# An explicit drain of GpSimd ahead of the last expert's three indirect writes

**Profile.** How to read it: one execution, slowest core, us unless ns; L and a number is a source line. 1 busy time by engine, 2 the same in 40 slices (tenths; PEclk the granted TensorE clock), 3 DMA queues, 4 the chain that set the end, 5 groups by cost and what they waited for, 6 DMA issues and landing times.

```text
span 736.5 us, 16224 instructions
## 1 busy us (share of the span) xinstructions
PE 691.3 (94%) x6093; PEld 622.0 (84%) x6094; DVE 438.0 (59%) x945; ACT 265.1 (36%) x600; POOL 177.0 (24%) x191
## 2 busy tenths in 40 slices
PE   5899889889999999999999999798999999999993
PEld 3577777779989999899899898688889989989892
DVE  5689999982216727637457388451656657356350
ACT  5344444461212212221213114232536556355330
POOL 5557776640000010010100102222311321311101
PEclk9899999868999999999999999999999999999998
DMA  9778766832010020020010340207365576475300
GB/s 274 171 192 227 206 184 173 238 100 98 0 44 1 1 43 0 0 43 0 17 26 0 88 184 1 73 0 267 114 244 191 160 252 228 122 252 181 128 15 23
DMA packets 44953, 84.00 MB, mean 114 GB/s; under 512 B 10830, under 2 KB 19024, under 8 KB 44784
## 3 DMA queue, kind: packets, MB, share of 16 engines
q1 hardware_dynamic: 40416, 72.26, 32.5%
q0 software_dynamic: 4496, 11.18, 4.7%
HBM read 73.83 MB, written 11.18 MB: 115 GB/s over the span
## 4 chain that ended last, share of the span: by engine, by line
PE 74%; DVE 12%; issue 5%; DMA 3%; POOL 2%; ACT 2%; DVEq 0%; ACTq 0%; POOLq 0%
PE ps L826 27%; PE ps L899 16%; PE ps L907 14%; PE ps L833 11%; DVE inv_all L1335 2%; DVE w_s L1282 2%; PE ps L699 1%; PE ps L891 1%; DVE x_t L1362 1%; DMA expert_lists<-entry,slot 1%; DVE max_d L1321 1%; PE ps L759 1%; DMA xg<-x_rows,entry_g 1%; DVE pl L1339 1%; DVE pl L1317 1%
## 5 line engine op out<-in xcount | busy, mean ns | idle before, releaser
L826 PE MATMUL ps<-x_s,w_s 128*128 128x384 f32 x1152 | 202.8, 336 | 0.8 <-DVEq L1492 0.8
L826 PEld LDWEIGHTS ps<-x_s,w_s 128*128 128x128 f32 x1152 | 201.9, 189 | 1.6 <-issue 1.2
L899 PE MATMUL ps<-x_s,w_s 128*128 128x256 f32 (+3 forms) x864 | 120.9, 300 | 2.0 <-DVE w_s L1282 1.1
L899 PEld LDWEIGHTS ps<-x_s,w_s 128*128 128x128 f32 x864 | 119.2, 190 | 3.5 <-issue 1.5
L907 PE MATMUL ps<-w_s,h_s 128*128 128x512 f32 x504 | 116.8, 391 | 0.0
L907 PEld LDWEIGHTS ps<-w_s,h_s 128*128 128x128 f32 x504 | 93.9, 188 | 19.1
L833 PE MATMUL ps<-w3o_s,h_s 128*128 128x512 f32 x432 | 101.5, 393 | 0.0
L1414 DVE TENSOR_TENSOR p_sb<-a_sb,ps 128x384 f32<-128x384 f32 x48 | 26.6, 555 | 118.3 <-ACT a_sb L1143 116.0
L833 PEld LDWEIGHTS ps<-w3o_s,h_s 128*128 128x128 f32 x432 | 80.9, 189 | 16.4
L1421 DVE CUSTOM_DVE_ANT_0 junk<-x_sb,wg 128x512 f32<-128x512 f32 x128 | 88.2, 689 | 4.1 <-DVE logits L1421 1.3
L608 POOL DMA_INDIRECT expert_lists<-entry,slot x18 | 20.6, 1144 | 290.9 <-DVE slot L1457 287.3
(11 more groups left out here) (138 smaller groups left out, 730.0 us busy)
## 6 DMA issues: line engine op xcount, KB each, us to landing
e_raw<-in_ew SPq DMA_DIRECT2D x16, 2048.0 KB, 8.2
qk_b<-in_qk SPq DMA_DIRECT2D x16, 582.0 KB, 4.1
v_b<-in_v SPq DMA_DIRECT2D x16, 288.0 KB
x_rows<-x_sb SPq DMA_DIRECT2D x18, 256.0 KB, 4.2
w_r<-in_w3t SPq DMA_DIRECT2D x16, 256.0 KB, 4.1
vw_b<-in_vwin SPq DMA_DIRECT2D x16, 240.0 KB, 3.5
vw_b<-in_vwin SPq DMA_DIRECT2D x16, 192.0 KB, 4.0
w_r<-in_wo SPq DMA_DIRECT2D x8, 256.0 KB, 6.4
```

The lines of the kernel that those rows point to most:

```text
L826: mm = nc.tensor.matmul(ps[:, 2 * (f % 2) + w, 0:C], w_s[:, s, col:col + P], x_s[:, r, k, :], start=(k == 0 and n == 0), stop=(k == KD - 1 ...
L899: mm = nc.tensor.matmul(ps[:, f % 2, 0:width], w_s[:, s, k * FF + f * P:k * FF + (f + 1) * P], x_s[:, r, k, c0:c0 + width], start=(k == 0 ...
```

**Old kernel.**

| what | value |
|---|---|
| time, median of 3 | 740.63 us |
| the profiled execution's own time | 738.22 us |
| its span in the trace | 736.5 us |
| TensorE busy | 691.3 us (94%) |
| VectorE busy | 438.0 us (59%) |
| ScalarE busy | 265.1 us (36%) |
| GpSimd busy | 177.0 us (24%) |
| indirect DMAs from GpSimd: list entries (L608), gathers (L619, L630), result writes (L644) | 18, 22 + 2, 24 |
| direct DMAs from GpSimd (L596, L599) | 2 |

**Task.**

```python
x = attention(q, k, v)                 # 2304 tokens x 512: pooled and banded attention, summed
x = ((x @ w1) * (x @ w2)) @ w3 @ w_out # [512,1024], [512,1024], [1024,1024], [1024,512]
logits = x @ w_gate                    # [512, 8]
expert_idx = np.argmax(logits, axis=1)
gate_w = softmax(logits)[expert_idx]
for e in range(8):
    mask = expert_idx == e
    out[mask] = gate_w[mask] * (np.maximum(x[mask] @ w1_e[e], 0.0) @ w2_e[e])
```

**Change tried.** One instruction is added to GpSimd's program: a drain, after the wait for the landing of expert 6's three writes and ahead of the wait for expert 7's first result tile.

```diff
             with po.Fori(0, E_ - 2) as e:
                 next_gather(e + 2)
                 next_scatter(e)
             next_scatter(E_ - 2)
+            po.drain()
             for m in range(M3):
                 scatter(E_ - 1, m)
```

**Outcome.** Change in run time: -0.47%.

| | before | changed |
|---|---|---|
| time, median of 8 | 739.88 us (738.57 to 740.91) | 737.05 us (733.02 to 737.71) |
| ratio to before, 95% interval | | 0.9953 (0.9936 to 0.9970) |
| the profiled execution's own time | 738.22 us | 733.02 us |
| its span | 736.5 us | 731.3 us |
| GpSimd's last drain | 5.627 us | 0.305 us |

The changed kernel is faster by 0.47% (0.30 to 0.64%), by the ratio 3.5 us of 739.88; the two medians lie 2.8 us apart. The two traces differ by more, 5.2 us.

A forecast was written before the change was run, and what follows sets the result against it. The prediction took GpSimd's 5.63 us closing drain at the block end to set the end: 740.63 - 5.63 + 0.25 = 735.3 us, with 0.3 us allowed for a fixed part 735.6 us, range 734.6 to 741.0 us.

The forecast's parts named there:

- What bounds the end: At the block end, after the last landing, only GpSimd's drain lasts: 5.63 us from 730.6 us, all on the path.
- The added drain is hidden: Ahead of expert 7, the new drain ends near 705.4 us, some 9 us before its result is ready, adding nothing.
- The price is work per transfer: GpSimd's closing drain: 5.63 us shared over 68 transfers, 83 ns each; 65 done in idle time, three left, 0.25 us.
- The rival, a fixed price,: At the block end, the drain still takes 5.63 us and time stays 740.6 us; chance of within 0.2% 0.38.
- The way to slower,: At expert 7, slow descriptor generation or a drain past 714 us delays the last writes, about 743 us; slower chance 0.05.
- The sum: For the whole kernel: 740.63 us less the 5.63 us closing drain, plus 0.25 us for three transfers, 735.3 us.
- the allowance of 0.3: At the block end, 0.3 us allowed for a fixed part of the last drain, taking 735.3 to 735.6 us.

**Why the prediction was right.**

The main cause is shown: the kernel before ended on a 5.627 us drain of GpSimd, in which it works off 68 transfers that it had issued in the whole run. The added drain does this for 65 of them in 5.382 us of idle time, and leaves three, 0.305 us, for the end. The drain is work per transfer, as the prediction took it to be; its point, 735.6 us, lay 1.45 us below the 737.05 us measured, inside its range.

- **What bounds the end.** The prediction read that nothing but GpSimd's closing drain lay between the last landing and the end. Right: with the drain added, the closing semaphore stands 0.8 us behind ScalarE's drain (730.4 to 731.2 us), and stood 6.1 us behind it before.
- **The added drain is hidden.** It was to end near 705.4 us, some 9 us before the next result (699.59 us and 5.63 us make 705.2, which changes nothing). It started at 699.2 us and ended at 704.6; the next write came at 714.79 us behind 17.44 us of idle, where it had been 17.43.
- **The price is work per transfer.** This was argued from a single drain, and the prediction said itself that its rows could not tell it from a fixed price: up to there it was a choice, at a chance of 0.57 for a faster kernel, that came out. The experiments show it. The drains with nothing in flight, and the part of the one behind expert 7's second write that follows the end of generation, follow 59 ns + 82 ns per transfer: 148 ns for one, 229 for two, 283 to 305 for three, 536 to 550 for six, 2687 for 32, 4058 for 49, 5382 for 65, 5550 for 67 and 5627 for 68, the largest miss being 22 ns. Cutting three writes from 128 rows to 16 left the drain at 305 ns, writes of 8 bytes a row cost what 2 KB rows do, and a drain behind two transfers and 121 other instructions of GpSimd took 229 ns.
- **The rival, a fixed price,** falls: by it the closing drain would still take 5.6 us behind the added drain, and it took 0.305. That the drain does this and not the mere place of one more instruction is shown by a plain semaphore increment in its stead: the closing drain took 5.627 us again, and the kernel 0.9982 (0.9954 to 1.0011) of the time before.
- **The way to slower,** a drain that runs past the next result, is real, but not at this place. With the drain moved behind expert 7's second write it ran 2.0 us past the last tile and held up the last write by that.
- **The size.** The sum had 5.63 us off and 0.25 us back, and allowed 0.3 us for a fixed part of the last drain, 5.0 us off in all; the closing drain came out at 0.305 us, so the sum's saving in the drain, 5.38 us, was 0.06 us too large, the fixed part of 59 ns, and the allowance of 0.3 mostly unneeded. The timed gain was smaller than the drain's 5.32 us in the first comparison, 3.5 us by the ratio (2.2 to 4.7), and in a second one of the same two kernels 6.0 us (4.1 to 7.9). With seven smaller drains in place of the one it was 4.5 us (2.9 to 6.1). The drain's figure lies inside two of the three intervals and 0.6 us above the first. In the one pair of traces a slower landing of the last write took back 0.57 us; in a later sitting, executions of the kernel before spread over some 6 us at granted clocks of 0.965 to 0.981. What made the first comparison come out low isn't settled; a steady loss of 2 us was not found again.

**What to carry to other kernels.**

Look behind the last landing: a sequencer row at the block end can be the longest thing on the path, though the page counts no engine busy there. Where GpSimd has issued many transfers, its closing drain costs by their number, and an explicit drain in a stretch in which GpSimd idles for longer than that takes the cost off the end. Put it where everything issued has landed and the idle time is longer than 82 ns per transfer; with the drain behind expert 7's second write, where this didn't hold, the last write started 2.0 us later. Moving those transfers to another engine's queue would be another way, which wasn't tried.

**What the runs showed of the hardware.**

GpSimd's drain has a price that grows with the transfers issued since the last drain, 82 ns each, and 59 ns besides. It held from 1 to 68 transfers, direct and indirect, with 8 bytes or 2 KB a row and with 16 or 128 rows. ScalarE's and SyncE's closing drains took 8 and 7 ns in the same block.

The Trainium skill, in "VectorE: DVE Perf Modes", section "The DRAIN you can't avoid", gives the drains of the runtime's preamble and postamble as a constant of about 12 ns on all five engines. The drains here are the kernel's own, at the end of its block, and no row shows the runtime's, so the page is not contradicted. But its figure can't be carried over: ScalarE's 8 and SyncE's 7 ns lie near it, TensorE's 71, VectorE's 180 and GpSimd's 5627 do not.

The Trainium skill, in "DMA: Bandwidth & Descriptors", section "SWDGE vs HWDGE vs iDMA", says that GpSimd writes the descriptors of its transfers into rings in on-chip memory. Whether the drain's work has to do with these rings no run here shows; it did not change with the number of rows in a transfer (305 ns with 16 or 128).

A drain also waits for generation and, in the one case that shows it, for landing of what is in flight: with two gathers outstanding a drain took 4.62 us for five transfers, and ended about 0.15 us behind the landing. With 67 transfers to work off, a write in flight added nothing beyond its generation: the drain ended 5.55 us behind that, the price of 67 transfers, and the write landed 3.4 us after its start at 737.17 us, so the landing fell inside the work.
